# Moving the last expert's eight up-weight remainders on VectorE into the expert before it

### Which function is being tuned?

```python
expert_idx = np.argmax(x @ w_gate, axis=1)
# the rows of each expert are gathered in disp[e, 0:capacity]
h = np.maximum(np.einsum('ecd,edf->ecf', disp, w1), 0.0)   # w1: 8 x 384 x 1024
y = np.einsum('ecf,efd->ecd', h, w2)                       # w2: 8 x 1024 x 384
out[i] = gate_w[i] * y[expert_idx[i], pos[i]]              # for the rows kept
```

### What does the change do?

For the last expert (E - 1 = 7) the eight `split_low1` on VectorE no longer follow expert 5. They stand inside expert 6's branch: three between its two relus, one behind the second, two behind the second `flip_low`, two behind the last `xe_low`; the first `split_low2` of expert 7 moves from between the relus to the end, in front of the other seven. On ScalarE two instead of four `split_high2` of expert 7 stand in front of expert 6's first `flip_high`, six behind the last `xe_high`. Other experts keep their order, and no operation is added or left out.

```diff
@@ ScalarE
             for e in range(1, E):
                 with act.If(rows[e] < P + 1):
+                    ahead = HF if e < E - 2 else 2
                     if FIRST <= e + 1 < E:
-                        for f in range(HF):
+                        for f in range(ahead):
                             split_high2(e + 1, f)
                     flip_high(e, 0, (0,))
...
                     if FIRST <= e + 1 < E:
-                        for f in range(HF, NFE):
+                        for f in range(ahead, NFE):
                             split_high2(e + 1, f)
@@ VectorE
+                    def last_low1(*fs):
+                        for f in fs:
+                            if e == E - 2:
+                                split_low1(E - 1, f)
+
                     flip_relu(e, 0, 0)
-                    low2(0)
+                    if e == E - 2:
+                        last_low1(0, 1, 2)
+                    else:
+                        low2(0)
                     flip_relu(e, 0, 1)
+                    last_low1(3)
                     flip_low(e, 0, 0)
                     if e < E - 1:
                         xe_low(e + 1, 0, bank[X_BANK[0]])
                     flip_low(e, 0, 1)
+                    last_low1(4, 5)
                     dve.sem_inc(s_fr[2], 2)
                     dve.sem_inc(s_fl, 2)
                     if e < E - 1:
                         for i in range(1, GT):
                             xe_low(e + 1, i, bank[X_BANK[i]])
+                    last_low1(6, 7)
+                    if e == E - 2:
+                        low2(0)
                     low2(1, 2, 3, 4, 5, 6, 7)
                 with dve.Else():
...
+                    if e == E - 2:
+                        for f in range(NFE):
+                            split_low1(E - 1, f)
...
                 if e < E - 1:
                     keep_meta(e + 1)
-                if e + FIRST < E:
+                if e + FIRST < E - 1:
                     for f in range(NFE):
                         split_low1(e + FIRST, f)
```

### Where does the old version spend its time?

The page is one execution under the profiler, slowest core; times in us unless marked ns, Lnnn a source line. Parts: engine busy times, 40 slices in busy tenths (PEclk is TensorE's granted clock), DMA queues, the critical chain, the costliest instruction groups (busy, mean ns, idle before and its releaser), DMA issues.

```text
span 422.6 us, 9352 instructions
## 1 busy us (share of the span) xinstructions
PE 405.4 (96%) x3194; PEld 390.4 (92%) x3195; DVE 265.7 (63%) x571; ACT 192.4 (46%) x442; POOL 184.8 (44%) x191
## 2 busy tenths in 40 slices
PE   6799999999999999999999999999999999999793
PEld 5698899999999999999999999998999999999682
DVE  6898877765427344273442789582979787556870
ACT  2879955441311113111132343434959578437651
POOL 3999818564222532225343677053503123012632
PEclk9999999999999999999999999999999999999897
DMA  6997027537970100001000256127978594726400
GB/s 240 402 364 253 3 76 213 142 95 252 370 268 2 37 19 0 0 0 37 19 0 0 74 141 204 49 72 271 374 283 248 175 319 143 246 59 223 137 20 10
DMA packets 34329, 61.74 MB, mean 146 GB/s; under 512 B 4798, under 2 KB 27310, under 8 KB 34288
## 3 DMA queue, kind: packets, MB, share of 16 engines
q1 hardware_dynamic: 31280, 55.92, 39.6%
q0 software_dynamic: 3008, 5.29, 3.7%
HBM read 47.92 MB, written 15.18 MB: 149 GB/s over the span
## 4 chain that ended last, share of the span: by engine, by line
PE 89%; DVE 5%; issue 1%; ACT 1%; POOL 1%; DMA 0%; DVEq 0%; POOLq 0%; ACTq 0%
PE bank L1419 24%; PE bank L1380 23%; PE bank L1602 8%; PE bank L1633 5%; PE bank L1653 5%; PE bank L1703 4%; PE bank L1364 3%; PE bank L1328 3%; PE bank L1668 2%; PE bank L1356 2%; PE bank L1571 2%; PE bank L1520 2%; PE bank L1314 1%; PE bank L1724 1%; PE bank L1341 1%
## 5 line engine op out<-in xcount | busy, mean ns | idle before, releaser
L553 POOL TENSOR_TENSOR g_low<-act_full,g_high 128x384 fp32r<-128x384 f32 x63 | 65.3, 1036 | 111.1 <-ACT g_high L697 111.1
L697 ACT ACTIVATE g_high<-act_full 128x384 fp32r<-128x384 f32 x64 | 33.7, 526 | 146.4 <-DVE act_full L1031 133.7
L1380 PE MATMUL bank<-x_split,w_high 128*128 (+1 forms) x384 | 98.6, 337 | 0.2 <-DVE w_low L944 0.2
L1025 DVE TENSOR_SCALAR neg<-bank,alpha_sb 128x384 f32<-128x384 f32 x64 | 39.4, 615 | 89.1 <-PE bank L1380 89.1
L611 POOL DMA_INDIRECT out<-y_out,token x24 | 31.9, 1330 | 88.5 <-ACT y_out L823 85.3
L1380 PEld LDWEIGHTS bank<-x_split,w_high 128*128 128x128 f32 x384 | 68.9, 188 | 0.9 <-DVE w_low L944 0.5
L1419 PE MATMUL bank<-w_high,g_high 128*128 128x384 f32 x189 | 64.5, 341 | 0.0
L1380 PE MATMUL bank<-x_split,w_low 128*128 (+1 forms) x192 | 64.4, 336 | 0.0
L1419 PE MATMUL bank<-w_high,g_low 128*128 128x384 f32 x189 | 63.8, 338 | 0.0
L1419 PE MATMUL bank<-w_low,g_high 128*128 128x384 f32 x189 | 63.8, 338 | 0.0
L1031 DVE SCALAR_TENSOR_TENSOR act_full<-bank,neg 128x384 f32<-128x384 f32 x64 | 35.7, 557 | 2.4
(11 more groups left out here) (171 smaller groups left out, 847.7 us busy)
## 6 DMA issues: line engine op xcount, KB each, us to landing
w_raw<-chunks SPq DMA_DIRECT2D x96, 192.0 KB, 5.0
w_raw<-chunks SPq DMA_DIRECT2D x32, 384.0 KB, 3.8
rk_in<-att_rk SPq DMA_DIRECT2D x12, 704.0 KB, 6.3
routed_rows<-fill SPq DMA_DIRECT2D x1, 5211.0 KB, 18.0
xe<-routed_rows SPq DMA_DIRECT2D x7, 579.0 KB, 6.1
v_in<-att_v SPq DMA_DIRECT2D x12, 200.0 KB, 6.1
out<-fill SPq DMA_DIRECT2D x1, 2304.0 KB, 23.3
x_split<-x_split POOLq DMA_DIRECT2D x18, 48.0 KB, 2.8
```

The lines of the kernel that those rows point to most:

```text
L553: pool.tensor_tensor(gl[:, f % 4, :], act_full[:, f % 2, :], gh[:, f % 4, :].bitcast(f32), ALU.subtract).then_inc(s_gl, 1)
L697: act.activation(gh[:, f % 4, :], act_full[:, f % 2, :], ACT.Copy).then_inc(s_gh, 1)
L1025: dve.tensor_scalar(neg[:, f % 2, :], h, 0.0, alpha_sb[:, f:f + 1], ALU.min, ALU.mult)\
L1380: last = mm(bank[f % 4][:, 0:G], a[:, f, w], x[:, kc, bass.ds(g * G, G)], start=kc == 0 and i == 0, stop=kc == KC - 1 and i == 2)
```

### What were the times without the change?

| | |
|---|---|
| device time, median of 3 | 423.09 us (422.62 to 424.03) |
| profiled execution: device time, span | 424.36 us, 422.6 us |
| TensorE (PE) busy | 405.4 us (96% of the span) |
| VectorE (DVE) busy | 265.7 us (63%) |
| ScalarE (ACT) busy | 192.4 us (46%) |
| chain of waits: PE, DVE | 89%, 5% of the span |
| granted TensorE clock 395 to 397, 397 to 399, 399 to 401, 401 to 403 us | 1.00, 0.64, 0.51, 1.00 of full speed |

### What was expected?

VectorE, not TensorE, was taken to set the end around expert 6. About 4.0 us off (2.16 idle, 1.84 slow clock) and some 0.5 us back in expert 7 were given as net about 3.6 us: 419.5 us, range 418.6 to 421.2.

### Did it help?

The edit saved 0.56% of the run time.

| | device time, median | executions |
|---|---|---|
| before | 422.96 us (422.53 to 424.15) | 7 |
| changed | 421.05 us (420.92 to 421.63) | 7 |

The ratio of changed to before is 0.9944, 95% interval 0.9926 to 0.9962: the change makes the kernel faster, by 1.9 us between the medians. That is inside the range of the prediction (418.6 to 421.2 us), but the forecast gain of about 3.6 us was nearly twice what the medians show. The two profiled executions lie 3.44 us apart (device times 424.36 and 420.92 us, spans 422.6 and 419.2 us), close to the forecast; 0.23 us of that was there already when expert 6's up product started (390.98 and 390.75 us), ahead of anything that the change moves. This gap between the profile and the medians is what the experiments had to explain.

What follows compares the result with a forecast made beforehand.

Steps and rivals of the forecast that it cites:

- 4.0 us off: Expert 6, TensorE from up product straight into turning: 2.16 us of idle time and 1.84 us of slow clock removed.
- 0.5 us back: Expert 7: its turning waits for relus behind eight down-weight low parts and small copies, some 0.5 us longer than before.
- the clock term: Expert 6's turning behind the idle time: 3.71 us at granted clock 0.51 against 1.87 behind expert 5; 1.84 us off.
- VectorE, and not TensorE, sets the end around expert 6: Expert 6's first relu comes at 396.50, behind eight up-weight low parts (3.83 us); TensorE stands idle 2.16 us.
- the new order does not hold expert 7's up product: Expert 7's up product can begin about 401.2; last low parts ready near 400.3 (rows) and 401.2 (weights).
- The way to the other side: Expert 7: short TensorE waits lower the clock, 4.1 us down product doubles, 0.5 us VectorE waits; about 424.5 us; slower: 0.02.

Runs made afterwards that it cites:

- the fastest version: Changed kernel with the last four of expert 7's eight down-weight low parts moved between and behind its relus: medians 420.48 and 420.07 us, ratio to before 0.9931 (second run).

### Why was the prediction right in direction and twice too large?

**Main cause.** In the kernel before, TensorE stood idle for 2.16 us in expert 6, because VectorE made eight low parts of expert 7's up weights (3.83 us) ahead of expert 6's first relu. The change spreads them over VectorE's waits, and that idle time vanishes. At full clock this is worth 2.35 us in expert 6, of which 0.80 us is lost again in expert 7: net 1.55 us in the traces, and 1.57 us between the medians (422.64 for before at full clock, 421.07 us for the changed kernel). Against the 40 of 91 executions of before in which the clock also fell, the gain is 3.33 us. The measured 1.9 us between the medians of seven executions each lies between the two.

**That the forecast time came out is in part luck.** The measured 421.05 us lies 0.15 us inside a range that ends at 421.2, and the medians of two more runs of the changed kernel are 421.20 and 421.02 us. The forecast of 419.5 us took a gain read from a profiled execution of 424.36 us off the median of others, 423.09 us. Its terms, 4.0 us off and 0.5 us back, also make 3.5 and not 3.6. Taken off the profiled execution they give 420.9 us; without the clock term, taken off the executions at full clock, they give 422.64 - 2.16 + 0.5 = 421.0 us. Either would have been close.

The sizes, from the start of the last up product to the start of the first down product on TensorE:

| | before, low clock | before, full clock | changed | four down parts moved too |
|---|---|---|---|---|
| expert 6 | 5.97 us | 4.36 us | 2.01 us | 2.01 us |
| expert 7 | 1.83 us | 1.84 us | 2.64 us | 1.76 us |

The 5.97 us of the first column, in the timeline of TensorE of the kernel before, lie between the starts of

```profile
394.88 0.39 PE L1703 MATMUL bank<-w_high,xe_low 128*128 128x512 f32 x1
...
400.85 0.46 PE L1653 MATMUL bank<-w_high,expert_g_high 128*128 128x384 f32 x1
```

**That VectorE, and not TensorE, sets the end around expert 6: right.** The first relu moved from 396.50 to 393.03 us, and the turning followed the up product without a gap. With all eight low parts in one block behind the second relu the kernel fell back to 422.65 us at full clock: that block made TensorE wait 1.85 us for the first low part of the relu output. So it is the spreading that gains.

**That 2.16 us of idle time and 1.84 us of slow clock come off, about 4.0 us: right for the profiled execution, wrong for the median, because of the second term.** The prediction subtracted both as if every execution had both. In the profiled execution it was so: 5.97 - 2.01 = 3.96 us. But the low clock came in 40 of 91 executions of the kernel before, whose mean granted clock was 0.990 to 0.992 and whose median was 424.40 us; the other 51 had 0.994 or more and 422.64 us. A second profile of the same kernel had the same idle time (2.17 us) and a clock of 1.00 behind it, and its turning took 2.05 us instead of 3.71 by the chain of waits (0.63 + 0.98 + 0.44). With the idle time filled by 16 useless transposes in the kernel before, no execution of 12 had the low clock, and the median was 422.66 us: only the upper kind had gone. The figures given for before held the hint: a median of 423.09 and a lowest time of 422.62 us, with 424.36 us for the execution that was profiled. The Trainium skill, "TensorE: Matmul & The Clock Gate", Part 1, says, of a kernel's start, that the gate watches a free-running window, so that the same kernel differs from run to run. The two kinds of executions behind one and the same idle time agree with it; no run here shows the window itself.

**That about 0.5 us comes back in expert 7: right in kind, too small.** Eight low parts of its down weights and two small copies stood in front of its first relu until 405.25 us, as forecast (about 405.2), while its up product ended at 405.2. It cost 0.80 us (1.84 to 2.64 us), since both halves of the relu became late at once: the turning waited 0.78 us, and ScalarE's copy of the first half, hidden behind the second half's turning before, held the down product for another 0.22 us. With four of those low parts moved between and behind the relus the step took 1.76 us and the kernel 420.07 us, 0.95 us under the changed kernel on the same chip; an earlier run of it took 420.48 us, and the traces of both show 0.85 us.

**That the new order does not hold expert 7's up product: right.** It started at 400.93 us, straight behind expert 6's down product, 4.2 us earlier than in the profiled execution of before (405.14 in the timeline; the 405.3 of the prediction is the chain of waits' figure); the last low part of its rows was ready at about 400.5 us, and the last low weight part, needed for the second half, at about 401.4 us.

**ScalarE's part.** The prediction gave it no term. That was right within the noise. With VectorE's part alone the kernel took 421.27 us against 421.07 us with both, on different chips, and the traces differ by 0.11 us; with ScalarE's part alone it took 422.70 us at full clock against 422.64 us.

**The way to the other side, the low clock brought by new short waits in expert 7 (forecast about 424.5 us, though its terms make 419.5 + 4.1 + 0.5 = 424.1), did not come.** One of 26 executions of the changed kernel had a mean clock under 0.994, at 421.71 us; where in it the clock fell is not known.

### What carries over to other kernels?

When a fixed lump of preparatory work on one engine stands in front of what the critical engine waits for, cut it up and put the pieces where that engine waits anyway; moved as one block it only changes which wait it lengthens. And before a slow-clock stretch is put into a sum, look whether the profiled execution lies at the median of the timed ones: a profile at the upper end may show a cost that only part of the executions pay. Check each later point where the earlier start now meets the next lump of the same engine; here it gave back 0.80 us of 2.35.

### What did the runs show of the hardware?

The same idle time of TensorE was followed by the low clock in some executions and not in others. By the mean clock it came in 40 of 91 with an idle time of 2.16 us, in 5 of 12 with 1.85 us, in none of 12 with 1.28 us, and in one of 12 with 1.18 us and then 0.25 us. The place was profiled in one of these, before's: 0.64 and 0.51 in the 4 us behind the idle time. In the kernels with waits of at most 0.8 us there (the changed one, VectorE's part alone, the fastest version) 3 of 47 executions had a mean clock of 0.991 or 0.992; where in them it fell was not profiled. With the idle time filled by transposes the low clock came in none of 12; whether transposes count there as matmuls do, or only a shorter idle time does, was not told apart. At the low level nine transposes took 1.92 us, at the full one 0.98.

Some of GpSimd's scatter issues took longer when they began during VectorE's block of weight low parts. In the timelines of GpSimd, the changed kernel first, then VectorE's part alone:

```profile
395.38 0.97 POOL L611 DMA_INDIRECT out<-y_out,token  x1 [0.33 <-issue]
402.35 3.69 POOL L611 DMA_INDIRECT out<-y_out,token  x1 [6.00 <-ACT y_out L823]
```

```profile
403.17 1.10 POOL L611 DMA_INDIRECT out<-y_out,token  x1 [0.30 <-issue]
```

The one at 402.35 met the block of 401.35 to 405.19 us and took 3.69 us, where one outside a block took 0.97. In the kernel before the one that met the up weights' block (392.76 to 396.59 us) took 4.41 us. Both ended 0.85 us behind the end of the block. But meeting a block is not enough: with VectorE's part alone three issues began and ended inside the same block of eight (401.46 to 405.29 us) and took 1.22, 1.10 and 1.10 us. The Trainium skill, "SBUF — State Buffer", section "SBUF: two separate sides", says that VectorE and GpSimd share a port pair, which one instruction holds as a whole: a VectorE operation in a mode with two ports then keeps GpSimd from writing its descriptors, and one with two SBUF inputs, as the low parts have, takes the pair only against a GpSimd operation that reads SBUF. By that, one low part of 0.48 us would hold an issue for its own length; neither the waits up to the end of a block of eight nor the short issues inside one are explained by it, and the cause stays open. The long issues were not on the path that set the end.

What stays open is why executions of the changed kernel at full clock still spread from 420.82 to 421.82 us. Two profiled ones (420.92 and 421.36 us) differ by 0.35 us already when expert 6's up product starts, so most of their difference arises earlier in the run, outside what was changed.
